# GpSimd's waits for landed rows behind its copies and gate gathers, two sums of the second layer ahead of the last low half of h, one VectorE wait dropped

**Trace summary.** One profiled execution on the slowest core, in us unless ns is written; L12 is line 12 of the kernel. 1 busy time (PEld: TensorE's weight loads), 2 busy tenths in 40 slices (PEclk: granted clock), 3 DMA queues, 4 the chain that ended last, 5 costly groups with the idle time before them and its releaser, 6 DMA issues.

```text
span 693.4 us, 13092 instructions
## 1 busy us (share of the span) xinstructions
PE 657.5 (95%) x4869; PEld 550.5 (79%) x4869; DVE 465.2 (67%) x817; ACT 320.7 (46%) x502; POOL 174.3 (25%) x200
## 2 busy tenths in 40 slices
PE   5999965999989999989999999999999999999998
PEld 4778853899889898977788888888888887888886
DVE  5778867766656566687898986168888616887510
ACT  4445522555545554564454654245454524455311
POOL 7312112667645536531600002200000220000000
PEclk9999985999999999999999999999999999999999
DMA  8999945755656766730711114211111111110011
GB/s 301 416 365 319 365 184 180 254 185 200 219 191 202 247 220 189 228 118 9 260 49 56 62 60 136 107 32 62 60 61 61 46 61 45 62 61 30 1 59 63
DMA packets 32504, 101.05 MB, mean 146 GB/s; under 512 B 6012, under 2 KB 6156, under 8 KB 32336
## 3 DMA queue, kind: packets, MB, share of 16 engines
q1 hardware_dynamic: 26288, 87.12, 36.1%
q0 software_dynamic: 6176, 13.41, 5.6%
HBM read 87.11 MB, written 16.80 MB: 150 GB/s over the span
## 4 chain that ended last, share of the span: by engine, by line
PE 53%; issue 2%; DVE 1%; DMA 1%; POOL 1%; ACT 1%; POOLq 0%; DVEq 0%; ACTq 0%
PE ps_c L1494 8%; PE ps_c L1495 8%; PE ps_c L1496 8%; PE ps_b L1495 5%; PE ps_b L1496 5%; PE ps_b L1494 5%; PE ps_f L1495 2%; PE ps_f L1496 2%; PE ps_f L1494 2%; PE ps_a L1495 2%; PE ps_a L1496 2%; PE ps_a L1494 2%; PE ps_a L1534 1%; DMA f_in<-x_dram,order 1%; POOL g_in L596 0%
## 5 line engine op out<-in xcount | busy, mean ns | idle before, releaser
L1131 DVE TENSOR_TENSOR w_lo<-raw,w_hi 128x1024 fp32r<-128x1024 f32 x64 | 80.1, 1262 | 49.7 <-ACT w_hi L755 42.1
L755 ACT ACTIVATE w_hi<-raw 128x1024 fp32r<-128x1024 f32 x64 | 67.8, 1060 | 62.0 <-PE ps_y L1496 47.8
L1154 DVE TENSOR_TENSOR u_lo<-u_f,u_hi 128x1792 fp32r<-128x1792 f32 x27 | 54.7, 2024 | 51.2 <-ACT u_hi L745 48.5
L1494 PE MATMUL ps_c<-c_hi,u_lo 128*128 128x512 f32 x216 | 85.3, 395 | 3.2 <-ACT f_p L714 1.3
L1496 PE MATMUL ps_c<-c_hi,u_hi 128*128 128x512 f32 x216 | 84.2, 390 | 0.0
L1495 PE MATMUL ps_c<-c_lo,u_hi 128*128 128x512 f32 x216 | 84.1, 390 | 0.0
L1494 PE MATMUL ps_h<-x_hi,w_lo 128*128 128x256 f32 x256 | 72.7, 284 | 0.4 <-DVE w_lo L1131 0.4
L1495 PE MATMUL ps_h<-x_lo,w_hi 128*128 128x256 f32 x256 | 72.5, 283 | 0.0
L1496 PE MATMUL ps_h<-x_hi,w_hi 128*128 128x256 f32 x256 | 72.4, 283 | 0.0
L699 POOL DMA_INDIRECT out<-f_out,order x16 | 17.7, 1109 | 210.1 <-ACT f_out L714 209.4
L714 ACT ACTIVATE f_u<-ps_c 128x512 f32<-128x512 f32 x58 | 34.7, 598 | 69.9 <-PE ps_c L1496 67.7
(11 more groups left out here) (216 smaller groups left out, 1506.5 us busy)
## 6 DMA issues: line engine op xcount, KB each, us to landing
raw<-wpack SPq DMA_DIRECT2D x64, 512.0 KB
u_f<-wunit SPq DMA_DIRECT2D x27, 512.0 KB, 3.3
v_sb<-vW SPq DMA_DIRECT2D x32, 390.0 KB, 5.7
k_sb<-kT SPq DMA_DIRECT2D x32, 250.0 KB, 5.2
q_sb<-qT SPq DMA_DIRECT2D x16, 384.0 KB, 6.0
x_dram<-x_buf SPq DMA_DIRECT2D x4, 1536.0 KB, 11.0
f_in<-x_dram SPq DMA_DIRECT2D x1, 2048.0 KB, 9.2
out<-f_out SPq DMA_DIRECT2D x8, 256.0 KB, 2.0
```

Of the source, the lines that this page charges most:

```text
L755: act.activation(w_hi[c % RING][:, :], raw[:, c % RAW, :], ACT.Copy).then_inc(s_whi, 1)
L1131: dve.tensor_tensor(w_lo[c % RING][:, :], raw[:, c % RAW, :], w_hi[c % RING][:, :].bitcast(F32), ALU.subtract).then_inc(s_wlo, 1)
L1154: dve.tensor_tensor(u_lo[n % UBUF][:, 1:8, :], u_f[n % UBUF][:, 1:8, :], u_hi[n % 2][:, :, :].bitcast(F32), ALU.subtract).then_inc(s_ulo, 1)
L1494: pe.matmul(out_, a_lo, b_hi, start=first, stop=False, skip_group_check=goes_on)
```

**Timings so far.**

| what | value |
|---|---|
| median of three runs | 697.3 us (694.83 to 698.79) |
| profiled execution, its own time | 695.18 us |
| its span in the trace | 693.4 us |
| TensorE (PE) busy, granted clock | 657.5 us (95%), 0.98 on the mean |
| VectorE (DVE) busy | 465.2 us (67%) |
| ScalarE (ACT) busy | 320.7 us (46%) |
| GpSimd (POOL) busy | 174.3 us (25%) |
| expert tiles, from the span's start | about 118 to 321 us |
| third layer's products | from 322.7 us |

**Task.**

```python
x = attention(q, k, v, mem_k, mem_v)            # chunks of 32, window 64; x becomes [3072, 512]
# layer 2: top-1 experts, tokens with x @ w_skip <= 0 pass unchanged
e = argmax(x @ w_gate); g = softmax(x @ w_gate)[e]
x[computed] += g * (relu(x @ w1[e]) @ w2[e])    # 8 experts, 512 -> 1024 -> 512
# layer 3
h = np.maximum(np.maximum(x @ w1, x @ w2), x @ w3)   # 512 -> 768
return h @ w_out                                     # 768 -> 512
```

**Modification.** In GpSimd's program the gather of the gates (next_gates) and the wait for landed rows (rows_there) become functions of their own. The wait for the rows of tile i - 1 now stands behind the copies of tile i. The load of the order, and the wait for the token list ahead of it, move behind the loop. In the last tiles the gates of the next tile are gathered behind the two loads of f_in. In VectorE's program the sums 1 to 3 of the second depth block are made before the low half of the last chunk of h, and the wait for all landed rows ahead of the third layer's units is gone.

```diff
--- before.py
+++ after.py
@@ -624,12 +624,13 @@
                 order_()
                 gather(idx_g)
 
+            def next_gates(i):
                 pool.tensor_copy(idx_q[:, :], gidx[:, bass.ds(i * TB + TB, TB)]).then_inc(s_idxq, 1)
                 pool.wait_ge(s_idxq, i + 2)
                 order_()
                 gather_gates()
 
-            def put_rows(i, more, meanwhile=None):
+            def put_rows(i, more):
                 pool.tensor_copy(idx_s[:, :], idx[:, bass.ds(i * TB, TB)]).then_inc(s_idxs, 1)
                 if more:
                     for t in range(TB):
@@ -642,8 +643,8 @@
                         out=x_dram[:, :], out_offset=bass.IndirectOffsetOnAxis(ap=idx_s[:, t:t + 1], axis=0),
                         in_=x_out[:, t, :], in_offset=None,
                         bounds_check=bound, oob_is_err=False).then_inc(s_scat, 16)
-                if meanwhile is not None:
-                    meanwhile()
+
+            def rows_there(i):
                 pool.wait_ge(s_scat, i * (16 * TB) + 16 * TB)
                 pool.sem_inc(s_landed, 1)
 
@@ -665,33 +666,45 @@
 
             take_rows(0)
             next_rows(0)
+            next_gates(0)
             pool.wait_ge(s_place, 1)
             list_tokens(0, 5)
-            put_rows(0, True, lambda: list_tokens(5, 8))
+            put_rows(0, True)
+            list_tokens(5, 8)
             take_rows(1)
+            rows_there(0)
             next_rows(1)
+            next_gates(1)
             list_tokens(8, 12)
-            put_rows(1, True, lambda: list_tokens(12, LT))
+            put_rows(1, True)
+            list_tokens(12, LT)
+            with pool.Fori(2, rest) as i:
+                take_rows(i)
+                rows_there(i - 1)
+                next_rows(i)
+                next_gates(i)
+                put_rows(i, True)
+
             pool.wait_ge(s_listed, 16 * LT)
             pool.dma_start(order[:, :], order_dram.rearrange("(p t) o -> p (t o)", p=P)).then_inc(s_order, 16)
-            with pool.Fori(2, rest) as i:
-                take_rows(i)
-                next_rows(i)
-                put_rows(i, True)
 
 
             for j in range(SPARE - 1):
                 i = rest + j
                 take_rows(i)
+                rows_there(i - 1)
                 next_rows(i)
                 if j == 0:
                     pool.wait_ge(s_order, 16)
                 load_rows(0, 2 * j, 2 * j + 2)
+                next_gates(i)
                 pool.wait_ge(s_fin, 32 * j + 32)
                 put_rows(i, True)
             i = rest + SPARE - 1
             take_rows(i)
+            rows_there(i - 1)
             put_rows(i, False)
+            rows_there(i)
 
             def store_rows(g, t):
                 n = g * TG + t
@@ -1351,14 +1364,13 @@
                     unit_sums(1)
                 if f == 6:
                     low_sums_3_4(0, 0)
-            sum_1(0, 1)
-            sums_2_3(0, 1)
+                    sum_1(0, 1)
+                    sums_2_3(0, 1)
             low_11_sum_4(0, 1)
             low_12(0, 1)
             low_sums_1_2(0, 1)
             sums_out(last)
             low_sums_3_4(0, 1)
-            dve.wait_ge(s_landed, rest + SPARE + 1)
 
             for g in range(NG):
                 for u in range(UNITS):
```

**Predicted.** TensorE was taken to bound the kernel, so only its gaps could be won: 4.1 + 1.9 + 0.9 + 1.3 = 8.2 us, of which 7.3 us expected, from 697.3 to 690.0 us, between 686.5 and 694.0 us.

**After the run.** Run time went down by 1.4%.

The changed kernel takes 687.8 us (median of four runs, 687.38 to 688.16). The kernel before, run beside it, took 697.96 us (694.83 to 698.79). The ratio is 0.9862, with a 95% interval of 0.9830 to 0.9895: by it 9.6 us, or 7.3 to 11.9 us, less (the two medians lie 10.2 us apart). The profiled execution took 687.57 us, its span is 685.8 us; TensorE's granted clock is 0.985 on the mean.

What follows compares the result with a forecast made beforehand.

Steps and rivals of the forecast that it cites:

- TensorE's gaps carry the gain: TensorE is busy nearly throughout, so only its own gaps can be won; sum 8.2 us, of which 7.3 us expected.
- 4.1 us of waits for gathered rows: TensorE's three gaps awaiting gathered rows of the next token tile; expected to go, 4.1 us.
- 1.9 us for the third layer's rows: TensorE's wait for f_in rows, now asked for ahead of two gate gathers; expected to go, 1.9 us.
- two waits of 1.3 us each: TensorE's waits at the layer's start: earlier sums win 0.9 us of one, dropping VectorE's landed-rows wait the other 1.3 us.
- The discount: Of the 8.2 us sum only 7.3 us expected, since an earlier gather may leave a piece of a gap.
- The step on the gates: GpSimd's gates gather while f_in rows land; f_in, requested ahead of two gate gathers, should arrive in time: 1.9 us.
- The step on VectorE: Third layer's start: sums fill VectorE's first idle, 0.9 us; dropping its second wait frees 1.3 us.
- The 0.35 us charged for the later low half of h: Layer's start: last low half comes about 0.6 us later, TensorE feels some 0.35 us, so 1.3 becomes 0.9 us.
- The way to a slower kernel: GpSimd's moved copies lengthen VectorE's weight splits some 0.7 us in each of eight tiles: 702.0 us; slower by over 0.5%, 0.04.

**Why the prediction was right, and where it was not.**

**The main cause.** GpSimd's queue was too slow for TensorE in the tiles of the expert layer, and TensorE stood still for gathered rows. It was too slow in two places. Ahead of the fourth tile GpSimd waited 3.6 us for the token list; in the last tiles it stood 4.5 to 5.0 us for scattered rows to land before it copied the next tile's, and 2.7 to 4.3 us for rows of the third layer (f_in), so that its round there took 24.0 to 26.9 us, where TensorE's tile without a gap takes 23.4. With GpSimd's edits alone the kernel took 689.4 us against 696.8 before, and TensorE's waits for such rows were gone (4.1 and 1.9 us before). With VectorE's edits alone it took 694.5 us, and they were there (5.1 and 1.2 us). The changed kernel takes 687.8.

**That TensorE's gaps carry the gain** was right. The forecast took away 4.1 us of waits for gathered rows and 1.9 us for the third layer's rows (which it calls the second layer's), and 0.9 and 1.3 us of two waits of 1.3 us each at that layer's start. In the profiles the stage with the first two is 6.3 us shorter, for 6.0 forecast; the way from there to the third layer's first product 1.1 us, for 0.9; the rest of the third layer 1.5 us, for 1.3. That is 8.9 us for a sum of 8.2.

**The discount** of 0.9 us, taken off that sum for a gap that an earlier gather might leave, was too large: 0.4 us of waiting for such rows is left. With it 690.0 us was forecast, 2.2 us above what was measured, inside the range.

**What was left out of the sum** is what a gap costs beyond its own length. At the full clock that is little: in the profile of before the gaps of 2.2, 0.3 and 1.6 us made their tiles 2.5, 0.6 and 2.0 us longer. Where the clock falls it is more. In three variants that kept one or both of the places (VectorE's edits alone; the order's load put back; the order's load moved alone) the gap was 3.0 to 3.1 us, the granted clock fell behind it to 0.66 on the mean of five microseconds, and the tile took 28.2 to 28.3 us instead of 23.4, so 4.8 us and not 3.0. With a gap of 2.24 us in the profile of before and of 2.7 us in another variant the clock stayed up. No such fall is in the tiles of the profiled execution of before, so none is in the 8.9 us.

**The spread between runs** stays open in part. The kernels with such gaps spread widely (692.2 to 699.3, 688.0 to 692.3 and 690.4 to 697.8 us; before, 692.6 to 699.5), the changed kernel by 0.8 us in four runs. That some executions of before have a longer gap and lose 4 to 5 us at it would explain why its medians lie 1 to 3 us above its profiled execution. Each run's mean granted clock points that way: of the thirty runs of before beside the variants, the nine with 0.978 to 0.980 have a median of 697.2 us, the twelve with 0.985 or more one of 695.6 us; and with the order's load put back the runs of 691.9 and 692.3 us have 0.980 and 0.983, those of 688.0 and 688.8 us have 0.988 and 0.985. But no trace of a long execution of before was taken, and one fall costs 1.8 us, less than these spreads, so this is argued and not shown.

**The step on the gates failed.** The prediction had the gathers of the gates (the factors of the next tile's rows), moved behind the loads of f_in, hide the landing of f_in, and with the earlier request bring the third layer's rows in time. With the gates alone put back ahead of those loads the kernel took 687.7 us, the changed kernel's time, and TensorE waited for neither kind of rows. With the wait for landed rows also put back it took 691.0 us. So it is copying while the scatter lands that keeps GpSimd nearly level with TensorE, with rounds of 24.0 us against 23.4 even without the gates' move; that move adds slack of some 5 us a tile, which eight tiles do not need. Whether the gates' place alone would have served as well, with the landed wait put back, was not tried.

**The parts do not add up singly.** On the kernel before, the order's load moved alone gave 2.3 us; put back alone in the changed kernel it cost 2.6. Gates and landed wait put back cost 3.2. GpSimd's edits together gave 7.5 us. Moving the order's load alone takes the gap at the fourth tile and lets one of 3.0 us stand in the last tiles.

**The step on VectorE** was right in its total: 2.2 us were forecast, 0.9 for the sums and 1.3 for the wait dropped. Alone on the kernel before they gave 2.2 us (0.3 to 4.0), and taken out of the changed kernel they cost 1.6. In the traces both 1.3 us waits come and go with them. The 0.35 us charged for the later low half of h did not show: TensorE waited 0.3 us for it before and after. The two edits were not run apart.

**The way to a slower kernel**, that GpSimd's copies would lengthen VectorE's splits of the weights by 0.7 us a tile, did not show: the 64 splits took 1,278 ns on the mean after and 1,262 before, 1.0 us in all. Its 702.0 us did not follow from its own terms either, as eight times 0.7 us on 697.3 gives 702.9.

**What to carry to other kernels.**

Where one engine's queue holds the gathers, copies and scatters of a pipeline, measure its round against that of the engine that bounds the kernel: as long as it is shorter, its waits are free, and once it is longer, every tile adds to a debt that the bounding engine pays in a gap, if the tiles are many enough. Put a wait for a landing behind all work that does not need it, and look first for the edit that brings the round level; slack beyond that bought nothing here. Count a gap of the matrix engine at more than its length where the traces show the clock falling behind it, and take a wide spread between runs as a reason to look for such a gap.

**What the hardware showed.**

The granted clock fell behind gaps of TensorE of 3.02, 3.03 and 3.09 us in an otherwise fully busy stretch, and stayed up behind gaps of 2.24 and 2.7 us. It fell about one microsecond after TensorE had gone on, not during the gap. Behind a fall products of 512 columns started 0.43 us apart instead of 0.23, and the fall cost 1.8 us.

A tile's two scatters, each of 128 rows of 2 KB, were costlier in their landing than in their issue: in the kernel before GpSimd needed 1.0 to 2.0 us for each of the two instructions, and then stood 4.5 to 5.0 us for the rows to land. The Trainium skill, in "DMA: Bandwidth & Descriptors", section "Anatomy of one DMA — SWDGE (gpsimd) path", says that the fixed cost of such a transfer is mostly the wait for its completion. The trace agrees in kind: 4.5 to 5.0 us of waiting against some 3 us to issue both.
